# Six of seven Strassen products in the wide form, and two more sums on VectorE

**Profiler page.** One profiled execution on the slowest core, in us unless ns is written; L12 is line 12 of the kernel. 1 busy time (PEld: TensorE's weight loads), 2 busy tenths in 40 slices (PEclk: granted clock), 3 DMA queues, 4 the chain that ended last, 5 costly groups with the idle time before them and its releaser, 6 DMA issues.

```text
span 732.2 us, 13751 instructions
## 1 busy us (share of the span) xinstructions
PE 725.4 (99%) x4305; PEld 648.7 (89%) x4305; DVE 605.3 (83%) x1341; ACT 501.3 (68%) x941; POOL 496.9 (68%) x436
## 2 busy tenths in 40 slices
PE   8999999999999999999999999999999999999998
PEld 6899999999999989988888888888888888888886
DVE  6888888888888987888888888788888888888875
ACT  8888888888886767575656666577565656575552
POOL 6778999999998787835654587677555454744340
PEclk9999999999999999999999999999999999999999
DMA  5786675675524232321111223232112211121101
GB/s 159 167 187 142 156 171 134 155 175 118 136 63 107 88 99 79 112 59 58 38 50 58 77 83 102 59 99 83 50 58 66 84 54 58 58 94 51 57 1 58
DMA packets 78287, 67.79 MB, mean 93 GB/s; under 512 B 9285, under 2 KB 66965, under 8 KB 78229
## 3 DMA queue, kind: packets, MB, share of 16 engines
q1 hardware_dynamic: 77940, 66.80, 34.2%
q10 hardware_dynamic: 288, 0.26, 0.1%
HBM read 46.23 MB, written 3.19 MB: 67 GB/s over the span
## 4 chain that ended last, share of the span: by engine, by line
PE 80%; POOL 9%; issue 4%; DMA 3%; DVE 3%; ACT 1%; SPq 0%; POOLq 0%; DVEq 0%
PE acc L969 34%; PE h_ps L949 17%; PE h_ps L944 5%; PE h_ps L942 5%; PE h_ps L945 5%; PE pt_ps L879 4%; PE pv_ps L894 2%; PE pv_ps L895 2%; PE s_ps L865 2%; PE s_ps L866 2%; POOL pt_lo L582 2%; POOL pt_hi L580 1%; DMA x_parts<-x_second 1%; DMA qqk<-qqk 1%; POOL x L598 1%
## 5 line engine op out<-in xcount | busy, mean ns | idle before, releaser
L644 POOL TENSOR_TENSOR wi_lo<-w_raw,wi_hi 128x512 fp32r<-128x512 f32 x96 | 98.6, 1027 | 185.1 <-ACT wi_hi L1065 182.5
L949 PE MATMUL h_ps<-xb,wi_hi 128*128 128x256 f32 x720 | 133.1, 282 | 0.6 <-DVE u_sb L1421 0.6
L649 POOL TENSOR_TENSOR wi_lo<-wi_sum,wi_hi 128x512 fp32r<-128x512 f32 x96 | 122.9, 1301 | 1.9 <-ACT wi_hi L1065 1.9
L949 PEld LDWEIGHTS h_ps<-xb,wi_hi 128*128 128x128 f32 x720 | 116.8, 189 | 5.3 <-DVE u_sb L1421 1.0
L1192 ACT ACTIVATE r_sb<-h_sb 128x512 f32<-128x512 f32 x96 | 60.0, 624 | 88.2 <-DVE h_sb L1432 78.5
L949 PE MATMUL h_ps<-xb,wi_lo 128*128 128x256 f32 x360 | 101.3, 282 | 0.0
L1252 DVE TENSOR_SCALAR_CACHE_REDUCE probs<-s_ps 128x768 f32<-128x768 f32 x96 | 91.8, 957 | 10.0 <-PE s_ps L866 7.0
L969 PE MATMUL acc<-g_hi,wo_late 128*128 128x512 f32 x288 | 91.9, 390 | 0.0
L969 PE MATMUL acc<-wo_late,g_hi 128*128 128x512 f32 x288 | 91.6, 390 | 0.0
L1071 ACT ACTIVATE probs<-probs,row_min 128x768 f32<-128x768 f32 x96 | 90.1, 938 | 2.0 <-DVE probs L1252 1.1
L879 PE MATMUL pt_ps<-ident_sb,probs 128*128 128x128 f32 x576 | 80.2, 274 | 1.0 <-DVE pt_lo L1259 0.9
(11 more groups left out here) (130 smaller groups left out, 1918.9 us busy)
## 6 DMA issues: line engine op xcount, KB each, us to landing
w_raw<-w_in_dram SPq DMA_DIRECT2D x96, 256.0 KB, 3.2
wo_raw<-w_out_dram SPq DMA_DIRECT2D x32, 256.0 KB, 2.9
raw<-qk_dram SPq DMA_DIRECT2D x15, 384.0 KB, 5.7
qqk<-kt SPq DMA_DIRECT2D x15, 384.0 KB, 4.4
raw_v<-v_dram SPq DMA_DIRECT2D x16, 192.0 KB, 5.5
x_parts<-x_second SPq DMA_DIRECT2D x16, 192.0 KB, 6.3
qqk<-qqk SPq DMA_DIRECT2D x15, 192.0 KB, 3.1
kt<-kt SPq DMA_DIRECT2D x15, 192.0 KB, 4.7
```

Source lines behind the costliest of these rows:

```text
L644: return nc.gpsimd.tensor_tensor(flat(lo[:, j]), w_raw[step % 2][:, cols], flat(hi[:, j]).bitcast(F32), ALU.subtract)
L649: return nc.gpsimd.tensor_tensor(flat(lo[:, j]), flat(full[:, j]), flat(hi[:, j]).bitcast(F32), ALU.subtract)
L949: last = mm(h_ps[bank][:, 0:Q], w[i][:, k * P:(k + 1) * P], x[j][:, k * Q:(k + 1) * Q], start=k == 0 and m == 0, stop=k == DK - 1 and m == 2)
```

**Timings so far.**

| what | value |
|---|---|
| median of 3 runs | 733.94 us (733.52 to 735.11) |
| profiled execution, its own time | 734.67 us |
| its span in the trace | 732.2 us |
| TensorE matmuls busy | 725.4 us, 99% |
| TensorE weight loads busy | 648.7 us, 89% |
| VectorE busy | 605.3 us, 83% |
| ScalarE busy | 501.3 us, 68% |
| GpSimd busy | 496.9 us, 68% |
| granted TensorE clock | full in every slice |
| TensorE's share of the chain that ended last | 80% |

**Reference program.**

```python
x = attn_out.transpose(0, 2, 1, 3).reshape(1536, 512)
h = x @ w_in                       # 512 x 2048
g = where(h > 0, h, exp(min(h, 0)) - 1)
x = g @ w_out                      # 2048 x 512
h = x @ w2_in
g = s * max(h, 0)**2 + b
out = g @ w2_out
```

**Change tried.**

`wide(step)` now returns the products of a step that are wide: none before step 9; 0, 1, 4 and 5 in a step that follows one with a combination of x on VectorE; all but product 2 in the others. The sums C12 and C21 come in halves where products 5 and 6 are wide. ScalarE's first activation waits for C12, now the last sum of that half of h. `load_w` takes the tiles that it loads as an argument; its calls are unchanged.

```diff
-WIDE, WIDE_FROM = (0, 1, 3, 4), STEPS + 1
-P1_ALL, U2_HALF, U2, U4, U3_HALF, U3, C11_HALF, C12, C11, C22, C21 = range(1, 12)
+WIDE_MORE, WIDE_LESS = (0, 1, 3, 4, 5, 6), (0, 1, 4, 5)
+P1_ALL, U2_HALF, U2, U4, U3_HALF, U3, C11_HALF, C12_HALF, C11, C12, C22, C21_HALF, C21 = ALL_SUMS = range(1, 14)
+SECOND = {0: P1_ALL, 1: U2, 3: U3, 4: C11, 5: C12, 6: C21}
 def wide(step):
-    return step >= WIDE_FROM
+    if step < STEPS + 1:
+        return ()
+    return WIDE_LESS if x_by_vector(step - 1) else WIDE_MORE
+
+def x_step(step):
+    q, p = step // STEPS, step % STEPS
+    first = 0 if q else 1
+    return (T1, T3, T2, T4)[p - first] if q + 1 < 2 * CHUNKS and first <= p < first + 4 else None
+
+def x_by_vector(step):
+    return x_step(step) is not None
+
+def is_sum(step, n):
+    return n not in SECOND.values() or any(SECOND[k] == n for k in wide(step))
...
-            def load_w(step):
+            def load_w(step, tiles=range(2)):
...
-                for n in range(2):
+                for n in tiles:
                     sp.dma_start(w_raw[buf][:, n * DM:(n + 1) * DM].rearrange("p (c n) -> p c n", n=P),
...
-                    if n == 4 and wide(step):
+                    if n == 4 and 0 in wide(step):
                         pe.wait_ge(added, summed(step, P1_ALL))
...
-                    if n in WIDE and wide(step):
+                    if n in wide(step):
...
                 if step > 1:
-                    act.wait_ge(added, summed(step - 2, C11))
+                    act.wait_ge(added, summed(step - 2, C12))
...
-                    act.wait_ge(added, summed(step, C21 if f else C11))
+                    act.wait_ge(added, summed(step, C21 if f else C12))
...
-                    if n in (P1_ALL, U2, U3, C11) and not wide(step):
+                    if not is_sum(step, n):
                         continue
...
-                    elif n == C12:
+                    elif n == C12_HALF:
                         dve.wait_ge(product_done, NP * step + 6)
                         dve.wait_ge(added, summed(step, U4))
                         last = tt(h_sb[0][:, other], bank[1], u4, ALU.add)
+                    elif n == C12:
+                        dve.wait_ge(added, summed(step, C12_HALF))
+                        last = tt(h_sb[0][:, other], rest[1], h_sb[0][:, other], ALU.add)
...
-                    else:
+                    elif n == C21_HALF:
                         dve.wait_ge(product_done, NP * step + 7)
                         last = tt(h_sb[1][:, first], bank[3], u3, ALU.add)
+                    else:
+                        dve.wait_ge(added, summed(step, C21_HALF))
+                        last = tt(h_sb[1][:, first], rest[3], h_sb[1][:, first], ALU.add)
                     last.then_inc(added, 1)
```

More of the change, by code:

```diff
@@ L6 @@
 from contextlib import ExitStack
+from functools import lru_cache
 F32 = mybir.dt.float32
@@ L72 @@
 W_PIECES = 4
-WIDE, WIDE_FROM = (0, 1, 3, 4), STEPS + 1
-P1_ALL, U2_HALF, U2, U4, U3_HALF, U3, C11_HALF, C12, C11, C22, C21 = range(1, 12)
-ALL_SUMS = range(1, 12)
-SUMS = len(ALL_SUMS)
+WIDE_MORE, WIDE_LESS = (0, 1, 3, 4, 5, 6), (0, 1, 4, 5)
+P1_ALL, U2_HALF, U2, U4, U3_HALF, U3, C11_HALF, C12_HALF, C11, C12, C22, C21_HALF, C21 = ALL_SUMS = range(1, 14)
+SECOND = {0: P1_ALL, 1: U2, 3: U3, 4: C11, 5: C12, 6: C21}
 BIT_PAIR = 2 * BITS
@@ L117, in weights_out_at, with summed @@
     return None
+@lru_cache(None)
 def wide(step):
-    return step >= WIDE_FROM
[L124 to L131, removed]
+    if step < STEPS + 1:
[7 more added lines that the diff above has]
+    return x_step(step) is not None
+@lru_cache(None)
+def summed(step, n=None):
+    if n is None:
+        return summed(step - 1, C21) if step else 0
+    return summed(step) + sum(m <= n for m in ALL_SUMS if is_sum(step, m))
+def is_sum(step, n):
+    return n not in SECOND.values() or any(SECOND[k] == n for k in wide(step))
 def operands(place, later):
@@ L1401, in sums @@
                         dve.wait_ge(product_done, NP * step + 2)
-                        if wide(step):
+                        if 0 in wide(step):
                             dve.wait_ge(added, summed(step, P1_ALL))
@@ L1405, in sums @@
                             dve.wait_ge(p1_kept, step + 1)
-                            if step:
-                                dve.wait_ge(added, summed(step - 1, C21))
+                            wait(dve, added, summed(step))
                         last = tt(u2, bank[1], p1, ALU.add)
```

**Estimate beforehand.** The prediction took TensorE to bound the two matmul layers and summed 733.94 - 0.6 (wide products) - 0.3 (U3 dropped) + 0.4 (two delayed steps) = 733.4 us, with a range of 732.2 to 735.1 us.

**Effect.** The kernel needs nearly the same time, 0.28% less.

The changed kernel takes 732.16 us (median of 7 runs, 731.66 to 732.9) against 734.18 us for the kernel before in its 7 runs: ratio 0.9972, 95% interval 0.9962 to 0.9983. It is faster by 2.0 us, where 0.5 us was forecast.

What follows compares the result with a forecast made beforehand.

Steps and rivals of the forecast that it cites:

- TensorE sets the pace and is almost never idle: In the two matmul layers, TensorE is busy almost without a gap; 0.6 us idle ahead of the narrow products, behind U3.
- 46 products become wide and save 0.013 us each, 0.6 us: In 23 of the 39 steps from 9 on, six products are wide instead of four, saving 0.6 us in all.
- Dropping U3 in 16 steps gives back perhaps 0.3 of 0.6 us: The 16 steps that keep four wide products lose U3, recovering perhaps 0.3 us of TensorE's 0.6 us idle time.
- The two more sums just fit into VectorE's step, and cost 0.4 us in about two steps: In 23 steps VectorE gets about 0.8 us more sums; two steps delay the seventh product by some 0.2 us, 0.4 together.
- The strongest way to the other side: VectorE's loop exceeds TensorE's 10.40 us step; 23 steps lose 0.1 to 0.15 us each, 736.0 us; slower by over 0.2%: 0.16.
- The sum: Whole-kernel time from the terms for wide products, U3 and delayed steps: 733.94 - 0.6 - 0.3 + 0.4 = 733.4 us.

**Why the prediction was wrong.**

The main cause of the 2.0 us is not that more products are wide. It is that in the 16 steps after a combination of x the sum U3 is gone, which had held up TensorE's last product in six of them. U3 is VectorE's addition of the second half of product 3; product 6, the last of a step, is written into the same PSUM bank and has to wait for it. With that half of the change alone (as many wide products as before, but product 5 instead of 3 in those steps) the kernel took 733.21 us against 734.08, a ratio of 0.9987, and the six steps became 1.23 us shorter in the trace. With the other half alone (six wide products in 23 steps, product 3 kept wide in the others) it took 733.99 us: nothing. Both together gave 732.16 against 734.18 us. Of the 2.0 us the trace has 1.4 in the products, 1.25 of them in those six steps; about 0.4 us more lies outside the span from the first to the last instruction (2.26 us before, 1.86 after).

- **TensorE sets the pace and is almost never idle.** Right: 725.4 us busy of 732.2, and 723.5 of 730.6 after.
- **46 products become wide and save 0.013 us each, 0.6 us.** Right in size: the 20 undisturbed steps with two more wide products went from 98.68 to 98.13 us, 0.014 us a product. The Trainium skill, TensorE: Matmul & The Clock Gate, section "Wait — 56ns, not 53.3ns?", gives each warm matmul a fixed cost of about 2.5 ns beside its columns, from which an estimate is 5 ns saved a product for two matmuls fewer; the trace shows 14, and the measurement decides.
- **Dropping U3 in 16 steps gives back perhaps 0.3 of 0.6 us.** This step failed: it gave back 1.25 us in six of them. The mechanism was named, and its size was read from the wrong number. The 0.6 us of the profile's page count the time between the end of one matmul's record and the start of the next, and a record lasts 0.28 us while matmuls start 0.12 us apart, so of each stall up to 0.16 us is covered. By the starts of the matmuls, the products of six such steps took 31.21 us where six undisturbed ones take 6 x 4.93 = 29.6: 1.6 us of stalls, two long (0.6 and 0.5 us) and four of about 0.1 us. The weight loads' row of the same page had 1.0 us behind U3.
- **Where the long stalls came from.** The prediction saw a combination on VectorE that took 1.05 us instead of 0.41 ahead of step 22, and used it for a cost there. It did not follow the same thing ahead of steps 20 and 28, where the combination of x (0.68 us) comes on top and the stall was 0.62 and 0.53 us. The instruction had two inputs in SBUF and ran beside a split on GpSimd: it ended 0.29 us after GpSimd's instruction did (430.73 and 430.44). With that GpSimd instruction cut to 32 columns, and its like in two later steps, it took 0.41 us, both stalls were gone and the kernel took 732.57 us against 734.08. By the Trainium skill, SBUF — State Buffer, section "Who interferes with whom", a VectorE instruction with two SBUF inputs contends with a GpSimd instruction that reads SBUF, and the one that issues later blocks; the trace agrees with 1.06 against 0.41 us.
- **The two more sums just fit into VectorE's step, and cost 0.4 us in about two steps.** The first part was right for the steps that have six wide products: 20 of the 23 show no new stall, and the first sum comes 1.31 us after the start of step 40 in both kernels. The cost was about right in size and not in place: steps 22 and 41 kept their 4.97 and about 4.95 us (each lost its 0.03 us of gain), and step 32 lost 0.33 us. There the sum U4 started at 558.27 though the sum ahead of it had ended at 557.81 and the last matmul of its product (the third of the step) at 557.35; about the same appears with product 3 kept wide in the 16 steps (5.25 us), and not with six wide products in all steps (4.91), nor with four (4.93). What delayed it was not found.
- **The strongest way to the other side, VectorE's loop getting longer than TensorE's step.** It did not happen in the change, but it lies close, and dropping U3 is what averts it. In 13 of the 16 steps after a combination of x the first sum comes 0.22 to 0.46 us later after the start of the step (in step 18 after 1.66 us instead of 1.32); with U3 gone this holds nothing up. With six wide products in all 39 steps, U3 among their sums, the kernel took 735.88 us. And six wide products in 23 steps without the relief in the other 16 lengthened the first steps after a combination of x by 0.2 to 0.35 us each, which used up the whole gain. The two halves of the change are worth more together than apart: 0.1 and 0.9 us alone, 2.0 together. The prediction priced each by itself.
- **The sum.** With the measured 1.25 us in place of 0.3 it would have been 733.94 - 0.6 - 1.25 + 0.4 = 732.5 us, within the seven runs (731.66 to 732.9). That it comes so near is in part luck: the sum has no term for the 0.4 us outside the span, and starts from a median 0.24 us below that of the seven runs. The trace has 1.4 us of the difference in the layers, and the median spans differ by 1.4 us (731.7 and 730.3). In the two profiles another 0.3 us lies ahead of the first step of the layers, where the start differs by up to 0.75 us between profiles of kernels that do the same work there, so it cannot be put down to the change. The 0.4 us outside the span appear in all three kernels with six wide products in a step (1.81 to 1.91 us between span and device time, against 2.01 to 2.47 in the three with at most four); why is open.

**What to carry to other kernels.**

Read a stall of TensorE from the starts of its matmuls against an undisturbed step, or from the weight loads' rows, and not from the idle time of the matmuls: short stalls hide behind the record of the matmul ahead. Compare the device time with the span too: here a fifth of the gain is in no row of the trace. When a change removes a sum, ask which PSUM bank that sum releases and who waits for the bank, before counting its own time. Where an engine is nearly full in some steps only, put added work into the others; VectorE had room for two sums in 22 of 23 steps, and with two more in each of the other 16 all but one of those got longer by 0.2 to 0.45 us.

**What the runs showed of the hardware.**

- A VectorE `tensor_tensor` with both inputs in SBUF, 0.41 us on its own, took 1.06, 1.05 and 0.94 us when a GpSimd `tensor_tensor` of 1.3 us was under way, and ended 0.29 us after it; the low parts of g, with one input in PSUM, kept their 0.7 us beside GpSimd's instructions.
- At full clock the wide product (two matmuls of 512 columns and two of 256) takes 0.70 us and the narrow one (six of 256) 0.715, for the same 1536 columns: the matmul count costs about 7 ns each.
- A `tensor_tensor` that was fast in one kernel can be slow in the next, as its start moves against GpSimd's: the combination S1 of step 20 took 0.54 us in the kernel before and 1.05 us in the one with the short splits, and ended 0.29 and 0.28 us after GpSimd's instruction.
